# A fused retention, mixing and MLP kernel: token mixing with seven block products instead of eight

## The edit

The mixing matrix (both weights side by side, 768 tokens by 1536 rows) is cut into four quarters of 384 tokens by 768 rows (384 of w_tok_r and the same 384 of w_tok_i), and z into two halves of rows by two halves of channels. The two-by-two block product is formed with seven block products. Four of the seven weight blocks are sums or differences of quarters, which DMAs issued by GpSimd with an accumulating add make in one of two raw buffers; signs are carried by the sign of the sines and cosines of the later tokens and by the scale of z's split. Sums of z are made in place by VectorE. A step is one product for one pair (batch, block of 128 channels of a half): six blocks of 128 rows, 384 tokens wide. There are 28 steps. VectorE adds a product to one, two or three quarters of the residual; some products go on accumulating in the same bank. The low part of z is all VectorE's; the weights of the channel product and of the token MLP are split by ScalarE and VectorE within mixing. The order of the channel product is by halves of tokens, and its operand has a place of its own. The order of the other weights changes too.

```diff
+PRODUCTS = 7
+NPAIR = B * 2
+STEPS = PRODUCTS * NPAIR
+NZ = 3
+K11, K21, K12, K22 = range(4)
+Z_KIND = (K11, K12, K11, K11, K22, K21, K12)
+Z_SIGN = (1.0, -1.0, -1.0, 1.0, -1.0, 1.0, 1.0)
+W_RAW = (0, 1, 1, 0, 0, 1, 0)
+Z_SUMS = (2, 3, 5, 6)
+Z_ADD = (K21, K22, K22, K11)
...
-BK_MIX = 0
+BK_MIX = (0, 0, 4, 4, 4, 0, 0)
...
+        def zs_wait(eng, s):
+            p, i = s // NPAIR, s % NPAIR
+            b = i // 2
+            if p == 0:
+                eng.wait_ge(zr_ready, b * NC + NC // 2)
+                eng.wait_ge(zi_ready, b * NC + NC // 2)
+            elif p in (1, 4):
+                eng.wait_ge(zr_ready, (b + 1) * NC)
+                eng.wait_ge(zi_ready, (b + 1) * NC)
+            else:
+                eng.wait_ge(z_sum, Z_SUMS.index(p) * NPAIR + i + 1)
+        def raw_wait(eng, p, third):
+            if p < 2:
+                eng.wait_ge(third_in[3 * (1 - p) + third], 16)
+            elif p == 4:
+                eng.wait_ge(t4_in[third], 16)
+            else:
+                eng.wait_ge((t3_in, t2_in, None, t1_in, w22_in)[p - 2], 16)
+        def third_at(tau):
+            p, third = tau // NPAIR + 1, tau % NPAIR
+            return (p, third) if 2 <= p < PRODUCTS and third < 3 else None
+        def middle_at(tau):
+            at = (11, 15, 19, 23, 26)
+            return at.index(tau) if tau in at else None
...
+            def load_third(e):
+                q, at = (2, 1, 0)[1 + e // 3], slice(e % 3 * THIRD, (e % 3 + 1) * THIRD)
+                if e == 3:
+                    sp.wait_ge(theta_lo, 2)
+                sp.dma_start(raw[:, q, at], tok[2 * q, :, at]).then_inc(third_in[e], 16)
             sp.dma_start(qkv_in[:, 0, 0:2 * DM], qkv[0, :, 0:2 * DM]).then_inc(first_qk_in, 16)
             sp.dma_start(qkv_in[:, 0, 2 * DM:4 * DM], qkv[0, :, 2 * DM:4 * DM]).then_inc(chunk_in[0], 16)
             sp.dma_start(cst[:, C_OUT:N_CONST], consts[:, C_OUT:N_CONST]).then_inc(decay_in, 16)
             load_chunk(1)
-            for i in range(P_TOK_A):
-                load_piece(i)
-            piece = P_TOK_A
+            for i in range(2):
+                at = slice(i * THETA_HALF, (i + 1) * THETA_HALF)
+                sp.dma_start(raw[:, 0, at], theta_w[:, at]).then_inc(theta_in[i], 16)
             for g in range(2, NG):
                 load_chunk(g)
-                if piece < P_TOK_B + NSTAGE:
-                    load_piece(piece)
-                    piece += 1
-            for i in range(piece, N_PIECES):
+                if g < 8:
+                    load_third(g - 2)
+            sp.wait_ge(zr_ready, NG)
+            sp.wait_ge(zi_ready, NG)
+            for i in range(N_PIECES):
                 load_piece(i)
...
+                if g == 6:
+                    pool.wait_ge(tok_lo, 3)
+                    pool.dma_start(raw[:, 1, :], tok[1]).then_inc(w12_in1, 16)
+                elif g == 8:
+                    pool.wait_ge(w12_in1, 16)
+                    pool.dma_start(raw[:, 1, :], tok[3], max_dma_last_dim=QC * 2, accum_op=ALU.add).then_inc(t3_in, 16)
+                elif g == 9:
+                    pool.wait_ge(tok_lo, 6)
+                    pool.dma_start(raw[:, 0, :], tok[1], max_dma_last_dim=QC * 2, accum_op=ALU.add).then_inc(w12_in0, 16)
+                elif g == 10:
+                    pool.wait_ge(w12_in0, 16)
+                    pool.dma_start(raw[:, 0, :], tok[3], max_dma_last_dim=QC * 2, accum_op=ALU.add).then_inc(t2_in, 16)
+            pool.wait_ge(tok_lo, 9)
+            pool.dma_start(raw[:, 1, :], tok[0]).then_inc(w11_in1, 16)
+            pool.wait_ge(w11_in1, 16)
+            pool.dma_start(raw[:, 1, :], tok[1], max_dma_last_dim=QC * 2, accum_op=ALU.add).then_inc(t1_in, 16)
+            for third in range(3):
+                pool.wait_ge(tok_lo, 9 + third + 1)
+                at = slice(third * THIRD, (third + 1) * THIRD)
+                pool.dma_start(raw[:, 0, at], tok[2, :, at], accum_op=ALU.add).then_inc(t4_in[third], 16)
+            pool.wait_ge(tok_lo, 15)
+            pool.dma_start(raw[:, 0, :], tok[3]).then_inc(w22_in, 16)
+            for half in range(2):
+                if half:
+                    pool.wait_ge(z_lo, STEPS)
+                for b in range(B):
+                    for k in range(NK):
+                        ut_low(b, k, half)
+            pool.wait_ge(mix_ready, STEPS)
+            for i in range(P_CH2A, P_CH1):
                 split_piece(i)
-            for n in range(2, NU):
-                z_low(n)
-                if n == NK:
-                    for k in range(NK):
-                        ut_low(0, k)
-                elif n == NU - 1:
-                    for k in range(NK - 1):
-                        ut_low(1, k)
-            ut_low(1, NK - 1)
-            pool.wait_ge(mix_ready, NU)
-            for i in range(P_T12, P_CH2 + N_CH2 // 2):
+            pool.wait_ge(m_ready, 4 * NK)
+            for i in range(P_CH1, P_CH2B):
                 split_piece(i)
             u2_low(0)
             u2_low(1)
-            for i in range(P_CH2 + N_CH2 // 2, N_PIECES):
+            for i in range(P_CH2B, N_PIECES):
...
+            def token_high(p, third):
+                at = slice(third * THIRD, (third + 1) * THIRD)
+                raw_wait(act, p, third)
+                if p >= 2:
+                    act.wait_ge(mix_ready, step_of(p - 1, 0))
+                act.activation(tw[:, p % 2, 0, at], raw[:, W_RAW[p], at], ACT.Copy).then_inc(tok_hi, 1)
...
+            def z_high(s):
+                p, i = s // NPAIR, s % NPAIR
+                zs_wait(act, s)
+                if s >= NZ:
+                    act.wait_ge(mix_ready, s - NZ + 1)
+                act.activation(zs[:, s % NZ, 0, :], z[:, Z_KIND[p], i, :], ACT.Copy,
+                               scale=Z_SIGN[p]).then_inc(z_hi, 1)
+            def ut_high(b, k, half):
+                act.wait_ge(y_kept, step_of((1, 4, 6, 5)[2 * half + k // 2], 2 * b + k % 2) + 1)
+                act.activation(u_half(0, b, k, half), res_half(b, k, half), ACT.Copy).then_inc(ut_hi, 1)
...
+                if g >= NG - 2 and g < NG + 1:
+                    act.wait_ge(y_ready, g)
+                    z_high(g - (NG - 2))
+            for tau in range(1, STEPS):
+                if tau + 2 < STEPS:
+                    z_high(tau + 2)
+                if third_at(tau) is not None:
+                    token_high(*third_at(tau))
+                if middle_at(tau) is not None:
+                    middle_high(middle_at(tau))
+            act.wait_ge(z_sum, 4 * NPAIR)
+            for half in range(2):
+                if half:
+                    act.wait_ge(z_lo, STEPS)
+                for b in range(B):
                     for k in range(NK):
-                        ut_high(0, k)
-            act.wait_ge(z_lo_r, NU)
-            act.wait_ge(z_lo_i, NU)
-            for k in range(NK):
-                ut_high(1, k)
-
-            def x2_high(b, c):
-                n = b * NC + c
+                        ut_high(b, k, half)
...
+            def token_low(p, third):
+                at = slice(third * THIRD, (third + 1) * THIRD)
+                dve.wait_ge(tok_hi, 3 * (p if p > 1 else 1 - p) + third + 1)
+                dve.tensor_tensor(tw[:, p % 2, 1, at], raw[:, W_RAW[p], at], f32(tw[:, p % 2, 0, at]),
+                                  ALU.subtract).then_inc(tok_lo, 1)
...
-            def z_low(n):
-                dve.wait_ge(z_hi, 2 * n + 2)
-                dve.tensor_tensor(z_split[:, n % 2, 1, 1, :], z_blk[:, n // NK, 1, n % NK, :],
-                                  f32(z_split[:, n % 2, 0, 1, :]), ALU.subtract).then_inc(z_lo_i, 1)
-
-            def keep_y(n):
-                dve.wait_ge(mix_ready, n + 1)
-                for half in range(2):
-                    part = res[:, n // NK, n % NK, half * HS:(half + 1) * HS]
-                    dve.tensor_tensor(part, ps[:, BK_MIX + 2 * (n % 2) + half, 0:HS], part,
-                                      ALU.add).then_inc(y_kept, 1)
+            def z_low(s):
+                p, i = s // NPAIR, s % NPAIR
+                dve.wait_ge(z_hi, s + 1)
+                what, hi, lo = z[:, Z_KIND[p], i, :], zs[:, s % NZ, 0, :], zs[:, s % NZ, 1, :]
+                if Z_SIGN[p] > 0:
+                    dve.tensor_tensor(lo, what, f32(hi), ALU.subtract).then_inc(z_lo, 1)
+                else:
+                    dve.scalar_tensor_tensor(out=lo, in0=what, scalar=-1.0, in1=f32(hi), op0=ALU.mult,
+                                             op1=ALU.subtract).then_inc(z_lo, 1)
+            def sum_z(s):
+                p, i = s // NPAIR, s % NPAIR
+                if p not in Z_SUMS:
+                    return
+                into = z[:, Z_KIND[p], i, :]
+                if p in (3, 6):
+                    dve.wait_ge(z_lo, step_of(2 if p == 3 else 1, i) + 1)
+                dve.tensor_tensor(into, into, z[:, Z_ADD[Z_SUMS.index(p)], i, :], ALU.add).then_inc(z_sum, 1)
+            def keep_y(s):
```

(188 more changed lines are left out.)

189 lines of the change are left out of this document (71 added, 118 removed).

## The computation

```python
# attention with decay, per head: state = gamma*state + k v^T ; y = q state / sqrt(D)
# B, H, S, D = 2, 8, 768, 64 ; d_model = 512
x = attn_out.transpose(0, 2, 1, 3).reshape(B, S, H * D)
theta = x @ w_theta
zr, zi = x * np.cos(theta), x * np.sin(theta)
y = np.einsum('ts,bsd->btd', w_tok_r, zr) + np.einsum('ts,bsd->btd', w_tok_i, zi)
u = x + y
x = u + np.maximum(u @ w_ch, 0.0)
# second block: d_tok = 256, d_ch = 1536
h = np.maximum(x.transpose(0, 2, 1) @ w_tok1, 0.0) @ w_tok2
u = x + h.transpose(0, 2, 1)
out = u + np.maximum(u @ w_ch1, 0.0) @ w_ch2
```

## The kernel as it stood

| | before |
|---|---|
| device time, median of 3 | 461.89 us (461.87 to 463.2) |
| the profiled execution's own time | 461.14 us |
| its span in the trace | 459.1 us |
| TensorE busy | 449.8 us, 98% |
| VectorE busy | 160.1 us, 35% |
| ScalarE busy | 104.4 us, 23% |
| GpSimd busy | 123.3 us, 27% |
| moved by the DMA | 31.21 MB |

### Profiler output for the unedited kernel

How to read it: one execution, slowest core, us unless ns; L and a number is a source line. 1 busy time by engine, 2 the same in 40 slices (tenths; PEclk the granted TensorE clock), 3 DMA queues, 4 the chain that set the end, 5 groups by cost and what they waited for, 6 DMA issues and landing times.

```text
span 459.1 us, 6208 instructions
## 1 busy us (share of the span) xinstructions
PE 449.8 (98%) x2748; PEld 394.5 (86%) x2748; DVE 160.1 (35%) x227; ACT 104.4 (23%) x157; POOL 123.3 (27%) x80
## 2 busy tenths in 40 slices
PE   7899999999999999999999999999999999999996
PEld 4677877999999999999989988888888888888885
DVE  3789999743211220225335411111311112111112
ACT  0365555632022120002123311111111111111110
POOL 1422320326063141499934880000000000000000
PEclk9999999999999999999999999999999999999999
DMA  8955570042000000044420000000200000200002
GB/s 307 415 216 206 226 275 1 0 129 101 1 0 1 1 0 1 1 140 165 156 91 1 0 1 0 0 1 0 93 0 0 1 0 15 78 0 1 0 0 93
DMA packets 8458, 31.21 MB, mean 68 GB/s; under 512 B 880, under 2 KB 2032, under 8 KB 7024
## 3 DMA queue, kind: packets, MB, share of 16 engines
q1 hardware_dynamic: 8288, 30.67, 18.1%
q10 hardware_dynamic: 144, 0.14, 0.2%
HBM read 27.67 MB, written 3.15 MB: 67 GB/s over the span
## 4 chain that ended last, share of the span: by engine, by line
PE 95%; DVE 2%; DMA 1%; ACT 1%; issue 0%; DVEq 0%; ACTq 0%
PE ps L622 85%; PE ps L679 2%; PE ps L639 2%; PE ps L693 2%; PE ps L776 1%; DMA cst<-consts 1%; PE ps L653 1%; PE ps L669 1%; DVE res L616 1%; DVE prob L473 1%; ACT L359 0%; DVE causal L535 0%; DVE w_sq L468 0%; ACT w_sq L352 0%; DVE z_split L523 0%
## 5 line engine op out<-in xcount | busy, mean ns | idle before, releaser
L622 PE MATMUL ps<-u,w_a 128*128 128x512 f32 x432 | 103.3, 390 | 0.0
L622 PEld LDWEIGHTS ps<-u,w_a 128*128 128x128 f32 x432 | 81.1, 188 | 16.7
L610 DVE SCALAR_TENSOR_TENSOR w_sq<-ps,w_sq 128x512 fp32r<-128x512 f32 x36 | 24.9, 692 | 156.7 <-ACT w_sq L447 156.7
L622 PE MATMUL ps<-w_a,z_split 128*128 128x384 f32 x384 | 68.5, 336 | 0.2 <-DVE z_split L523 0.2
L622 PEld LDWEIGHTS ps<-w_a,z_split 128*128 128x128 f32 x384 | 66.6, 188 | 0.6 <-issue 0.5
L447 ACT ACTIVATE w_sq<-ps 128x512 fp32r<-128x512 f32 x36 | 21.5, 599 | 168.1 <-PE ps L622 168.1
L622 PE MATMUL ps<-w_sq,z_split 128*128 128x512 f32 x216 | 51.9, 389 | 0.0
L622 PE MATMUL ps<-w_sq,w_b 128*128 128x512 f32 x216 | 51.4, 390 | 0.0
L622 PEld LDWEIGHTS ps<-w_sq,z_split 128*128 128x128 f32 x216 | 40.6, 188 | 8.4
L622 PEld LDWEIGHTS ps<-w_sq,w_b 128*128 128x128 f32 x216 | 40.6, 188 | 8.4
L622 PE MATMUL ps<-u,w_sq 128*128 128x384 f32 x192 | 35.1, 338 | 0.0
(11 more groups left out here) (67 smaller groups left out, 463.7 us busy)
## 6 DMA issues: line engine op xcount, KB each, us to landing
stage<-weights SPq DMA_DIRECT2D x28, 512.0 KB, 3.3
qkv_in<-qkv SPq DMA_DIRECT2D x11, 1024.0 KB, 5.8
cols_out<-res SPq DMA_DIRECT2D x12, 256.0 KB, 2.3
qkv_in<-qkv SPq DMA_DIRECT2D x2, 512.0 KB, 5.1
cst<-consts SPq DMA_DIRECT2D x1, 256.0 KB, 5.7
cst<-consts ACTq DMA_DIRECT2D x1, 138.5 KB, 4.8
```

Of the source, the lines that this page charges most:

```text
L610: dve.scalar_tensor_tensor(out=h2[:, f % 2, 1, :], in0=bank(BK_H2 + f % 4), scalar=0.0, in1=f32(h2[:, f % 2, 0, :]), op0=ALU.max, op1=ALU. ...
L622: mm = pe.matmul(dst, left(l), right(r), start=first and n == 0, stop=last and n == 2, skip_group_check=True)
```

## Measured

Faster: a run takes 2.7% less time than it did.

| | before | after |
|---|---|---|
| device time, median (lowest to highest) | 461.88 us (461.69 to 463.2) | 449.38 us (447.99 to 451.21), 4 runs each |
| ratio after to before | | 0.9729, 95% interval 0.9706 to 0.9753 |
| the profiled execution's own time | 461.14 us | 449.38 us |
| its span | 459.1 us | 447.6 us |
| TensorE busy | 449.8 us | 437.8 us |

The change makes the kernel 12.5 us faster (by the interval 11.4 to 13.6 us).

The account below looks back on a forecast made before the run. TensorE, busy 98% of the span, was taken to bound the kernel; 461.9 - 12.2 + 0.5 + 0.8 + 1.0 = 452.0 us, range 449.5 to 458.5.

Parts of the forecast that it names:

- 1.0 us for the start of mixing: Start of mixing: shorter steps, with the last angles beside them, may cost 1 us.
- 0.5 us for VectorE's falling behind: Third, fifth and sixth products: VectorE falls some 3 us behind but works 6 us ahead; 0.5 us reaches TensorE.
- 12.2 us for the 72 matmuls: Mixing on TensorE: 576 matmuls become 504; the 72 that go save 12.2 us, all on the path.
- The price of a matmul: Mixing on TensorE: 0.1695 us per matmul of 384 columns, from 118 started in 20.00 us.
- The wait for the last addition: End of mixing: the first channel product now waits for the last addition, costing 0.8 us.
- The transfers: Accumulating weight transfers: 1.18 MB plain takes about 8 us; 12 to 30 us of room even if twice as slow.
- the forecast's way to a slower kernel: Fourth and fifth weight blocks: transfers over 25 us each, or holding up GpSimd, make TensorE wait some 16 us: 466 us.
- GpSimd's late splits: GpSimd's late splits should still end ahead of their use; no cost was put in the sum.

## Review

### Why the prediction was right in direction and 2.6 us too high

**The main cause of the measured gain is the 72 matmuls that mixing no longer has.** Seven block products in place of eight take 504 matmuls of 384 columns for 576. Put back in the changed kernel (one product computed twice), they bring the old time back: 462.1 us beside 463.0 us for the old kernel on the same chip (ratio 0.9983, 0.9964 to 1.0003), and by the traces TensorE's work from the last angles on grew by 12.5 us, to within 0.3 us of the old kernel's. The whole change gained 12.5 us by the medians, so everything else nets to a few tenths of a microsecond.

**The steps that failed are three terms of the sum, all of them too pessimistic:** 1.0 us for the start of mixing, which was not paid and became 0.2 us gained (1.2 us of the error); 0.5 us for VectorE's falling behind, of which nothing reached TensorE (0.5 us); and 12.2 us for the 72 matmuls, which were worth 12.5 us (0.3 us). Together they are 2.0 us of the 2.6 us; the remaining 0.6 us lies within the spread of the executions (447.99 to 451.21 us).

**The price of a matmul was 0.3 us short in all.** I took 0.1695 us from 118 matmuls that fell into 20 us. Such a count takes in matmuls that lie half outside, as records of 0.335 us overlap. Gapless stretches of 486 and 636 matmuls give 0.1734 to 0.1738 us, so 72 are 12.5 us and not 12.2 us.

**"VectorE falls some 3 us behind, 0.5 us of it reaches TensorE" failed in its working too.** I laid durations end to end: 0.92 us for a 768-wide pass, 0.553 us for an addition from PSUM, 82 us in about 85 us, and three products over their 12.2 us. (I gave these as 13.0 to 13.3 us; by the same prices they are 13.2 to 13.6 us.) The records are as long as that (0.95 and 0.55 us), but they overlap, and VectorE starts one every 0.87 and 0.46 us. By starts it is 75.4 us in 87.4 us. The third product comes to 11 x 0.87 + 1.14 + 4 x 0.46 = 12.5 us in 12.5 us. The low parts never come more than 0.4 us later than they would with no backlog, and TensorE waited for VectorE nowhere in mixing. The Trainium skill ("VectorE: DVE Perf Modes", section on the TRN2 errata) has both numbers for a pass from SBUF: 58 + N cycles at 0.96 GHz, 0.86 us for 768 columns, an estimate which agrees with the 0.87 us between starts here, and N + 151 cycles for a single operation, 0.96 us, which agrees with the 0.95 us of the records. For 384 columns from PSUM the same table has 120 + N cycles, 0.525 us; the trace has 0.46 us between starts, and the trace decides.

The worry itself was sound, only its size was not. With 15 more passes of VectorE (13.05 us) in mixing, the stretch to the last matmul grew by 7.3 us and the kernel took 457.3 us. The room, for work at these places, is some 5.7 us: the change uses VectorE nearly to its limit and stays on the right side.

**"The start of mixing may cost 1 us" was wrong, by sign.** No measured row stood behind this term. I saw shorter steps beside the last angles. But the first product needs z of only the first half of the tokens, done long before. In the old kernel VectorE made the second unit's low part behind its work on the last chunk, and TensorE stood idle for 0.2 us there; after, TensorE passes from the angles through the whole of mixing without a gap.

**The wait for the last addition was right:** 0.8 us forecast, a gap of 0.69 us seen, and with the wait relaxed the stretch was 0.9 us shorter and the kernel took 448.4 us.

**The transfers were right to leave out of the sum, though their room was put too high.** Accumulating ones of 1.18 MB took 8.9 to 12.2 us from issue to landing, plain ones from GpSimd 5.5 to 6.6 us; the forecast's way to a slower kernel asked for over 25 us each. (From 512 KB in 3.3 us a plain one should take 7.4 us; I wrote 8.) The room was said to be 12 to 30 us. One transfer of 384 KB had 9.2 us and took 10.2 us; ScalarE stood 1.0 us for it, and TensorE never waited for any. That GpSimd's late splits end ahead of their use was right too: TensorE waits for none.

**What the prediction did not ask is whether every slot taken out is also gained.** With 72 matmuls left out of the old kernel (their terms are then missing from its output) and nothing else changed, the stretch to the last matmul shrank by 10.4 us only. TensorE stood 1.9 us there for the third unit's low parts: the split took 3.8 us from the end of the first unit, and the second unit had only 2.1 us of matmuls left in that time, where the old kernel has 4.2 us. In the changed kernel TensorE waits for no split of z. It has three buffers of split z instead of two, and VectorE makes the low parts alone, 955 ns each, where the mean beside GpSimd was 1619 ns; no run shows which of the two is needed, nor whether the old arrangement with other matmuls left out would have stalled.

### What to carry to other kernels

Price an instruction by the distance between starts in a busy stretch, not by its record and not by a count in a short window: on VectorE the records are 9% too long for 768 columns and 20% for 384 from PSUM, enough to turn "over the limit" into "fits". When work is taken off the engine that binds, ask what its helpers did behind that work: with 72 matmuls taken out of the last blocks of the old kernel's units, a split of 3.8 us stood out from behind 2.1 us of matmuls, and 1.9 us of the 12.5 us were lost. And how near a helper is to binding is told by adding work to it: 13.05 us added, 7.3 us paid, some 5.7 us of room, which its busy share of 98% in mixing does not tell.

### What the runs showed of the hardware that was not expected

- TensorE's granted clock can fall in the first 20 us, in the old kernel's arrangement and in the new one. In the trace of the old kernel with 72 matmuls less it was 0.55 from 7.6 to 10 us, near the lower of the two levels (1.2 of 2.4 GHz), and 0.64 from 17 to 21.7 us, where twelve matmuls of 512 columns of the first angles took 4.57 us in place of 2.96 us. In the second trace of the changed kernel it was 0.72 from 14 to 20 us. Until 5.2 us TensorE had run only the four idle matmuls, and it waited in between for the first data and for VectorE. With the sixth product computed twice, executions with a mean granted clock of 1.0 took 460.49 to 461.89 us and those with 0.996 took 462.27 to 462.97 us, so a part of the spread goes with the clock. Not all of it does: three executions of the changed kernel with a mean clock of 1.0 took 447.99, 449.38 and 451.21 us. No experiment tested it.
- The first sixteen score matmuls took 1.29 us before and 2.08 us after, in both at a granted clock of 1.0 in the rows. Other runs of the changed kernel show anything from 1.2 to 2.1 us, so it is not the change. Its cause stays open.
- Accumulating transfers of 1152 KB took 8.9 to 12.2 us from issue to landing (four of them), where plain ones of that size from GpSimd took 5.5 to 6.6 us (three). Other transfers ran beside them, so no clean ratio follows.
